# Cluster logits straight into token order by twelve narrow matmuls, and the operand casts moved from GpSimd to VectorE

### What is the reference?

```python
# q, k, v: (2 batches, 8 heads, 768 tokens, 64); centroids: (8 heads, 16 clusters, 64)
q_assign = np.argmax(np.einsum('bhsd,hcd->bhsc', q_n, c_n), axis=-1)
k_assign = np.argmax(np.einsum('bhsd,hcd->bhsc', k_n, c_n), axis=-1)
mask = q_assign[:, :, :, None] == k_assign[:, :, None, :]
scores = scale * np.matmul(q, k.transpose(0, 1, 3, 2))
scores = np.where(mask, scores, -1000000000.0)
attn = np.exp(scores - np.max(scores, axis=-1, keepdims=True))
attn = attn / (np.sum(attn, axis=-1, keepdims=True) + 1e-09)
attn_out = np.matmul(attn, v)
```

### What does the change do?

The wide matmuls, the copy of their result, the SBUF buffer `wide` and the three transposes are gone. Instead `x32` is the stationary operand, 128 tokens at a time, and the centroids (32 columns) are moving: twelve matmuls give the logits by token directly, eight in tile 3 and four in tile 4 (one tile later in the first pair). The order of the columns changes with it, which the index into `onehot` follows. The casts into `hi_t` move from GpSimd to VectorE, at the end of VectorE's tile; the subtraction into `lo_t` stays on GpSimd.

```diff
@@ GpSimd
-            def high(n, j):
-                pool.wait_ge(x32_done, 4 * n + j + 1)
-                if j == 0:
-                    for h in range(2):
-                        pool.wait_ge(s_stack[(n - 1) % 2][h], 96 * ((n - 1) // 2) + 96)
-                cols = slice((j % 2) * GQ, (j % 2 + 1) * GQ)
-                nc.gpsimd.tensor_copy(hi_t[j // 2][:, cols], x32[j // 2][:, cols]).then_inc(h_done, 1)
...
                     if n < PAIRS and s - first in range(4):
-                        high(n, s - first)
                         low(n, s - first)
@@ TensorE
-            def clusters(n):
-
-                pe.wait_ge(x32_done, 4 * n + 4)
-                for half in range(2):
+            def clusters(n, part, free):
+
+                if free is not None:
+                    pe.wait_ge(*free)
+                if part == 0:
+                    pe.wait_ge(x32_done, 4 * n + 4)
+                w = cent_t[:, n % PPB, :]
+                for t in range(part * T // 3, (part + 1) * T // 3):
                     for qk in range(2):
-                        rows = slice((2 * half + qk) * 2 * C, (2 * half + qk + 1) * 2 * C)
-                        last = nc.tensor.matmul(ps[rows, 7, 0:GQ], cent_t[:, n % PPB, :], x32[qk][:, half * GQ:(half + 1) * GQ], start=True, stop=True)
-                last.then_inc(c_wide, 1)
-
-            def clusters_by_token(n):
-
-                pe.wait_ge(c_out, n + 1)
-                for c in range(GT):
-                    last = tr(ps[:, 7, c * P:(c + 1) * P], wide[:, c * P:(c + 1) * P])
-                last.then_inc(c_ready, 1)
+                        dst = ps[:, 7, t * 4 * C + qk * 2 * C:t * 4 * C + (qk + 1) * 2 * C]
+                        last = nc.tensor.matmul(dst, x32[qk][:, t * P:(t + 1) * P], w, start=True, stop=True)
+                if part == 2:
+                    last.then_inc(c_ready, 1)
...
-                    if s == 2 + first and not last:
-                        clusters(n)
+                    if s == 3 + first and not last:
+                        clusters(n, 0, None)
+                        clusters(n, 1, None)
+                    if s == 4 + first and not last:
+                        clusters(n, 2, None)
...
-                    if s == 3 + first and not last:
-                        clusters_by_token(n)
@@ ScalarE
-            def wide_out(n):
-
-                act.wait_ge(c_wide, n + 1)
-                if n:
-                    act.wait_ge(c_ready, n)
-                nc.scalar.copy(wide[:, :], ps[:, 7, 0:GQ]).then_inc(c_out, 1)
@@ VectorE
             def high(n, j):
 
                 dve.wait_ge(x32_done, 4 * n + j + 1)
+                if n and j == 0:
+                    for h in range(2):
+                        dve.wait_ge(s_stack[(n - 1) % 2][h], 96 * ((n - 1) // 2) + 96)
                 cols = slice((j % 2) * GQ, (j % 2 + 1) * GQ)
                 nc.vector.tensor_copy(hi_t[j // 2][:, cols], x32[j // 2][:, cols]).then_inc(h_done, 1)
...
+                    if first and s < 4:
+                        high(1, s)
+                    elif s < 3 and not first and not last:
+                        high(n, s + 1)
+                    elif s == TPP - 1 and n + 1 < PAIRS:
+                        high(n + 1, 0)
```

More of the change, by code:

```diff
@@ L188, in clustered_attention_moe_mlp @@
         ibuf = at("ibuf", [P, 7, P], I32)
-        wide = at("wide", [P, GQ])
         attn.close()
@@ L239, in clustered_attention_moe_mlp @@
         s_stack = [[sem(f"s_stack{i}{h}") for h in range(2)] for i in range(2)]
-        c_wide = sem("c_wide")
-        c_out = sem("c_out")
         c_ready = sem("c_ready")
@@ L746, in masks @@
                 for t in range(T):
-                    last = nc.tensor.transpose(dst[:, t * P:(t + 1) * P], onehot[:, 2 * (t % GT) + t // GT, :], ident_b[:, :])
+                    last = nc.tensor.transpose(dst[:, t * P:(t + 1) * P], onehot[:, t, :], ident_b[:, :])
                 last.then_inc(t_ready, 1)
@@ L793, in _ @@
             pe.wait_ge(s_cent_ok, 1)
-            clusters(0)
-            clusters_by_token(0)
+            for part in range(3):
+                clusters(0, part, None)
             masks(0, (c_read, 1))
@@ L1052, in out_32 @@
                     if j == 0:
-                        act.wait_ge(c_wide, n)
+                        act.wait_ge(c_ready, n)
                 dst = x32[j // 2][:, (j % 2) * GQ:(j % 2 + 1) * GQ]
@@ L1091, in _ @@
             nc.scalar.activation(warm[:, 0:1], zeros[:, 0:1], ACT.Exp)
-            wide_out(0)
             mask_out(0)
@@ L1126, in body @@
                         exps(tile + 1, 0, 1 - par)
-                    if not last and s == 2 + first:
-                        wide_out(n)
                     if not last and s == 7:
```

### What did one profiled run look like?

The page is one execution under the profiler, slowest core; times in us unless marked ns, Lnnn a source line. Parts: engine busy times, 40 slices in busy tenths (PEclk is TensorE's granted clock), DMA queues, the critical chain, the costliest instruction groups (busy, mean ns, idle before and its releaser), DMA issues.

```text
span 779.5 us, 11705 instructions
## 1 busy us (share of the span) xinstructions
PE 729.4 (94%) x3973; PEld 621.2 (80%) x3973; DVE 419.5 (54%) x770; ACT 375.0 (48%) x716; POOL 179.0 (23%) x280
## 2 busy tenths in 40 slices
PE   2799999999999996999999999999999999999994
PEld 1688998988989974868888888788888888888883
DVE  4588887889879864565555555453222212222121
ACT  2677878777787933666565656532111111111010
POOL 6333423343547962101010101100002000020001
PEclk8799999999999998999999999999999999999997
DMA  8875365553728257674536543430001000010001
GB/s 179 180 173 120 75 139 115 134 122 86 198 62 225 92 205 188 212 289 169 208 125 244 177 189 122 121 110 0 1 1 54 1 1 0 1 55 0 1 1 54
DMA packets 61325, 86.28 MB, mean 111 GB/s; under 512 B 32576, under 2 KB 34768, under 8 KB 60752
## 3 DMA queue, kind: packets, MB, share of 16 engines
q1 hardware_dynamic: 55728, 75.23, 34.0%
q0 software_dynamic: 3376, 6.35, 2.3%
q10 hardware_dynamic: 2160, 3.93, 1.5%
HBM read 56.01 MB, written 9.05 MB: 83 GB/s over the span
## 4 chain that ended last, share of the span: by engine, by line
PE 81%; DVE 7%; ACT 3%; issue 2%; another core or an unknown queue 1%; ACTq 1%; DMA 1%; POOL 1%; SPq 1%; DVEq 0%; POOLq 0%
PE ps L995 17%; PE ps L709 12%; PE ps L785 7%; PE ps L1010 6%; PE ps L1012 6%; PE ps L1011 5%; PE ps L911 4%; PE ps L912 3%; PE ps L913 3%; PE ps L757 3%; PE ps L761 3%; PE ps L924 3%; PE ps L926 3%; PE ps L925 3%; PE ps L772 2%
## 5 line engine op out<-in xcount | busy, mean ns | idle before, releaser
L1268 ACT ACTIVATE g<-ps 128x512 f32<-128x512 f32 x48 | 28.7, 598 | 205.4 <-PE ps L995 205.4
L1651 DVE CAST gt_h<-g 128x512 fp32r<-128x512 f32 x48 | 20.5, 427 | 179.7 <-ACT g L1268 179.6
L1390 DVE TENSOR_TENSOR pt_l<-ps,pt_h 128x384 fp32r<-128x384 f32 x192 | 98.0, 551 | 33.9 <-ACT pt_h L1101 32.9
L1355 DVE TENSOR_REDUCE nmax<-ps 128x1 f32<-128x768 f32 x96 | 91.0, 948 | 7.2 <-PE ps L761 7.2
L1077 ACT ACTIVATE probs<-ps,nmax 128x768 f32<-128x768 f32 x96 | 88.3, 920 | 7.8 <-DVE nmax L1355 7.2
L1101 ACT CAST pt_h<-ps 128x384 fp32r<-128x384 f32 x192 | 84.3, 487 | 15.6 <-PE ps L709 15.1
L709 PE MATMUL ps<-ident,probs 128*128 128x128 f32 x576 | 82.6, 275 | 2.0 <-ACT probs L1077 1.0
L995 PE MATMUL ps<-x2t_h,wl 128*128 128x512 f32 x192 | 74.9, 390 | 1.4 <-DVE wl L1567 1.4
L1010 PE MATMUL ps<-wh,gt_l 128*128 128x512 f32 x192 | 74.8, 389 | 0.0
L995 PE MATMUL ps<-x2t_h,wh 128*128 128x512 f32 x192 | 74.7, 389 | 0.0
L1011 PE MATMUL ps<-wl,gt_h 128*128 128x512 f32 x192 | 74.7, 389 | 0.0
(11 more groups left out here) (200 smaller groups left out, 1484.4 us busy)
## 6 DMA issues: line engine op xcount, KB each, us to landing
raw<-in_moe_w SPq DMA_DIRECT2D x32, 1024.0 KB, 7.5
ka<-hi_t SPq DMA_DIRECT2D x32, 192.0 KB
raw<-in_moe_w_in SPq DMA_DIRECT2D x4, 1024.0 KB, 6.2
raw<-in_moe_w_out SPq DMA_DIRECT2D x4, 1024.0 KB, 7.8
xg<-xs ACTq DMA_DIRECT2D x15, 256.0 KB
qn<-in_q SPq DMA_DIRECT2D x16, 192.0 KB, 3.6
kn<-in_k SPq DMA_DIRECT2D x16, 192.0 KB, 3.8
vn<-in_v SPq DMA_DIRECT2D x8, 384.0 KB, 4.4
```

The costliest lines, as they stand in the source:

```text
L1355: nc.vector.reduce_max(nmax[:, s % 4:s % 4 + 1], halves(score_bank(s)), AX.XY, negate=True).then_inc(m_ready, 1)
L1390: nc.vector.tensor_tensor(pt_l[g % 2][at_p], ps[:, 4 + half, 0:GQ].rearrange("p (c n) -> p c n", c=GT), pt_h[g % 2][at_p].bitcast(F32), AL ...
```

### What were the times without the change?

| | before |
|---|---|
| time, median of 3 runs | 781.97 us (780.98 to 782.31) |
| the profiled execution | 780.98 us, span 779.5 us |
| TensorE busy | 729.4 us (94% of the span) |
| VectorE busy | 419.5 us (54%) |
| ScalarE busy | 375.0 us (48%) |
| GpSimd busy | 179.0 us (23%) |

### What happened to the run time?

Slower: a run takes 0.88% more time than it did.

| | before | after |
|---|---|---|
| median | 782.19 us (780.98 to 786.02, 7 runs) | 790.54 us (787.90 to 791.14, 7 runs) |
| ratio after / before | | 1.0088 (95% interval 1.0062 to 1.0113) |
| the profiled execution | 780.98 us, span 779.5 us | 789.68 us, span 788.2 us |

The change made the kernel slower by 0.9%. The ratio with its interval is worked out from the single runs; that of the two medians alone is 1.0107. First the page of the changed kernel: the busy time, its share and the number of instructions of each engine.

A forecast was written before the change was run, and what follows sets the result against it. TensorE was taken to bound the attention stage; 782 + 7 (net TensorE work) + 3 (casts) - 3 (wait given back) made about 789 us, forecast as 788 because overlaps blunt the first terms, range 781.5 to 795.

The forecast's parts named there:

- TensorE as the bound: In the attention stage TensorE is the bound, busy 29.51 of 30.00 us, so work added to it counts nearly in full.
- The cost of a pass: Twelve float32 matmuls per head pair make 24 passes of 32 columns, 0.095 us each likeliest, 2.3 us for 24.
- What was removed: Per head pair TensorE loses four wide matmuls, 0.85 us, and three transposes, about 0.4 us: 1.25 us together.
- The casts on VectorE: VectorE takes four casts per pair, 0.7 us each in the prologue; most fit its slack, the rest costs +3 us.
- The give-back: TensorE's 0.49 us wait per pair for the cluster comparison shrinks as longer tiles let VectorE get ahead: up to 3 us.

### Why was the prediction right in its direction and time, and where its terms were off?

The forecast was 788 us against 782, and 790.54 us against 782.19 were measured. The main cause of the slower kernel is that TensorE, which bounds the attention stage, got more work than it lost. (The length of a tile is read here from the distance between two of the exponentials that ScalarE does, one per tile, in the profiled executions.) Twelve float32 matmuls per head pair are 24 passes, each behind the load of a 128x128 float32 operand, and a pass takes 0.116 to 0.124 us whether 32, 64 or 80 columns follow. With the narrow matmuls alone, and the casts left on GpSimd, the kernel took 789.47 us against 782.18, a ratio of 1.0091 against 1.0088 for the whole change. With the casts moved alone it took 784.24 us.

Point by point:

- **TensorE as the bound: right.** It was busy 29.51 of 30.00 us in the stage before and is busy 30.00 of 30.00 after.
- **The cost of a pass: mis-sized.** The prediction put a pass with 32 columns at 0.095 us, below the 0.12 us that it had itself read from the by-token product with 80 columns, because it let the pass shrink with its columns. It doesn't: going from 32 to 64 columns left sixteen loads at 1.93 us and the four tiles at their lengths. The 24 passes cost about 2.8 us per pair: the four tiles grew by 0.70 us in sum, tile 5 lost 0.75 us of waiting, and 0.95 + 0.39 us of old work went, which makes 2.79, and 24 times 0.116 is as much. The forecast was 2.3. So the net work added is 1.45 us per pair, 10 us over seven pairs, where 7 had been put. That the load of the large operand sets the time isn't shown by itself, since no run changed the load; a fixed cost of that size for any load and matmul is ruled out by six bfloat16 transposes that ran 0.05 us apart.
- **What was removed: nearly right.** The prediction put 0.85 us for the wide matmuls and 0.4 for the transposes. The wide matmuls were worth 0.95 us in tile 2, since there was also a gap of 0.25 us ahead of their weight load. The transposes took 0.39 us from load to load; when they alone left tile 3, it shrank by 0.25 us, and the six transposes of the probabilities behind them took 0.94 us instead of 0.82.
- **The casts on VectorE: wrong mechanism.** The prediction added 3 us, with 0.7 us per cast from the prologue, a few tenths in every pair, and said that VectorE would keep tile 2 from shrinking. With the casts moved alone the kernel did take 2.1 us more (784.24 against 782.18), but no pair got steadily longer. In the loop a cast takes 0.33 to 0.35 us, in slack that was there, and tile 2 shrinks by 0.95 us with the casts on either engine. The 0.7 us of the prologue are the mean of four casts of 0.35 to 1.18 us, which ran beside GpSimd's subtractions; in the loop GpSimd waits for the cast. What can be traced to the casts is about 1 us, once: GpSimd's subtraction, which follows the cast, now runs in the middle of the gate's small VectorE operations at the start of the sixth pair, and one of them takes 0.94 us instead of 0.17; TensorE then waits 1.2 us for VectorE, where it had waited 0.2. This is seen in the three profiled kernels that have the casts on VectorE and in none of the three that leave them on GpSimd. The other 1 us with the casts alone is a later start and one-off longer tiles, whose cause is open.
- **The give-back: right mechanism, larger size.** The prediction allowed up to 3 us, by TensorE's visible wait of 0.49 us per pair for the cluster comparison. The tile with that wait shrinks by 0.75 to 0.78 us; with 0.74 us in the first pair, which has no such product and loses other waits, that is 5.4 us over seven pairs. The load of the product's weights waited too, and the gap before it was 0.78 us. That TensorE's longer tile 4 gives it back, without any relief of ScalarE or GpSimd, is shown for half of it: with nothing but the three transposes moved from tile 3 into tile 4, which grows by 0.36 us, the gap before the load falls to 0.39 us, tile 5 shrinks by 0.43 us and the kernel takes 779.87 us against 782.18. For the other half GpSimd's relief is ruled out, since with the casts left on GpSimd the gap is gone as well; the ScalarE copy, which is gone too, isn't told apart from the added work.
- **What the prediction had no term for:** in this profile the first two tiles are 1.24 us longer, and a stall around tile 7 of the seventh pair makes 1.34 us.

So the sum is, for the profiled executions: 10.2 (work) - 5.4 (wait filled) + 1.05 (the gate) + 1.24 (the first tiles) + 1.34 (the stall) + 0.3 (a later start), about 8.7 us, which is the difference of the spans, 788.2 and 779.5. The forecast of +6 us was near it in part by luck, because errors of both signs nearly cancelled: the work and the give-back both were too small, the casts too large, and the one-off places missing.

The 1.24 us go with the granted clock of TensorE. These are the stretches from 26 us on in the kernel after; the third number from the end of a row is the clock, here 0.50, 0.50 and 0.70:

```profile
26.00:28.00 2.00, 1.75 (x8) 1.29 (x8) 1.53 (x2) 1.40 (x3) 0.00 (x0) 0.50 0.96 209
28.00:30.00 2.00, 2.00 (x9) 1.90 (x8) 0.63 (x2) 1.37 (x4) 0.00 (x0) 0.50 0.61 141
30.00:32.00 2.00, 2.00 (x13) 2.00 (x12) 1.43 (x3) 1.30 (x5) 0.70 (x1) 0.70 0.92 209
```

and in the kernel before:

```profile
26.00:28.00 2.00, 1.75 (x9) 1.29 (x9) 1.26 (x2) 1.42 (x3) 0.00 (x0) 0.67 0.96 206
28.00:30.00 2.00, 1.81 (x14) 1.57 (x14) 1.42 (x2) 1.97 (x5) 0.41 (x1) 1.00 0.55 133
30.00:32.00 2.00, 1.81 (x15) 1.56 (x14) 1.81 (x3) 2.00 (x6) 1.71 (x4) 1.00 1.05 238
```

In both, TensorE had stood nearly idle until about 23.6 us, waiting for the stacked operands, and the clock was at its lower level (0.50, 1.2 GHz). By the averages in these rows it reached the upper one (1.00, 2.4 GHz) near 27.3 us before and near 31.2 us after, and three transposes of the probabilities took 0.52 us at 27.5 us before and 0.87 us at 27.7 us after. Whether the change delays it is open. Of the 1.24 us, 0.35 are in the first tile of every other profiled kernel, also of the two without the narrow matmuls, so they go with the one profile of the kernel before; with the transposes moved the clock rose near 29 us. The first two tiles together were 1.22 us longer with the narrow matmuls alone, but 0.49 with 64 columns, which has the same passes, and 0.35 with the casts alone. With the narrow matmuls alone the records give no fall of the granted clock (1.00 in every stretch), while groups of two or three matmuls that took 0.49 to 0.60 us later on took 0.84 to 0.99 us until 30.9 us; so the recorded clock can't carry this point for that run, and the durations have to.

The stall of 1.34 us is also open. In the waits of the kernel after it is a wait of ScalarE whose releaser is given as `remote`, which names none of the core's engines:

```profile
ACT pt_h L1079 <- remote: 2.3, 1, 2.3
```

A similar one of 1.3 us at the same tile is in the run with the transposes moved, which is a faster kernel, and none is there with the narrow matmuls alone or with 64 columns. With the casts alone tile 7 of the sixth pair is 0.96 us longer, with 0.25 taken back. So nothing ties it to what was changed; no run was made on it.

The Trainium skill has a line for the main term: "TensorE: Matmul & The Clock Gate", section "LDWEIGHTS (loading the stationary operand)", gives the time of a load as the stationary operand's columns over 1.2, in ns. An estimate from it is 107 ns for 128 columns. The trace agrees roughly, with 116 ns from load to load in the narrow matmuls and 124 in the by-token product, though the record of one load lasts 190 ns. For the casts, "SBUF — State Buffer", section "SBUF: two separate sides", says that VectorE and GpSimd share one pair of ports as an exclusive lock, held for a whole instruction, where VectorE's operation uses two ports or has two inputs in SBUF. The trace agrees in effect: a cast takes 0.70 us in the mean beside GpSimd and 0.33 to 0.35 us without it, and the 0.17 us operation takes 0.94 us and ends at 193.80 us, GpSimd's of 1.00 us at 193.77. Which mode the operation is in, no run here shows.

### What carries over to other kernels?

Where TensorE is the bound, count float32 passes and price each by its weight load: making the large operand stationary and the small one moving turned 4 wide matmuls (8 records) and 3 transposes per pair into 24 passes with a load each, and cost 2.8 us of TensorE's time where 1.34 were saved, beside a ScalarE copy for which no row shows a wait. Look for the wait of the bounding engine first, and move work that it already has into it: three transposes moved by one tile filled half of the wait that the change filled with new work, and made the kernel 0.4% faster. The other half, 0.39 us before the weight load in six pairs, was still open after that. When moving work to an engine with slack, price it by rows where its neighbours do what they will do at the new place, and look where it lands among the rare operations, not only in the common tile.

### What did the runs show of the hardware that was not expected?

- A float32 matmul of 32, 64 or 80 columns behind a 128x128 float32 load costs the same: 0.116 to 0.124 us per pass, two passes each.
- A VectorE operation on 128x6 elements in SBUF took 0.94 us when GpSimd began a 1.00 us subtraction 0.09 us before it, and 0.17 us in the kernel before, without one.
- TensorE's wait for a result costs more than its matmul rows show: 0.49 us there, 0.78 us at the weight load, and 0.75 to 0.78 us in the length of the tile. With the transposes moved, the matmul rows show no wait at all where the weight load still has 0.39 us.
- After the same idle stretch and nearly the same work, the clock rose near 27.3 us in one profile, near 29 in a second and near 31.2 in a third; the first two tiles of the third are 1.24 us longer than those of the first.
